# Two operand-preparation jobs moved within the steps of a seven-product expert layer

**Profile.** How to read it: one execution, slowest core, us unless ns; L and a number is a source line. 1 busy time by engine, 2 the same in 40 slices (tenths; PEclk the granted TensorE clock), 3 DMA queues, 4 the chain that set the end, 5 groups by cost and what they waited for, 6 DMA issues and landing times.

```text
span 895.9 us, 14699 instructions
## 1 busy us (share of the span) xinstructions
PE 879.8 (98%) x5362; PEld 814.6 (91%) x5362; DVE 646.4 (72%) x1254; ACT 441.7 (49%) x778; POOL 228.0 (25%) x189
## 2 busy tenths in 40 slices
PE   8999999998999999999999999999999999999998
PEld 7999999998989899989998999999999999999997
DVE  3655655687575857586677998878878878878875
ACT  5617464664442434433344764644644644654553
POOL 4644103298810349850246000000000000000000
PEclk9999999999999999999999999999999999999999
DMA  9984765432100012110024210000000000000100
GB/s 274 225 219 136 161 142 131 115 106 85 58 1 1 1 30 77 49 48 1 1 71 142 70 48 1 35 0 0 35 0 0 35 0 0 35 0 0 37 1 36
DMA packets 95541, 53.93 MB, mean 60 GB/s; under 512 B 37248, under 2 KB 86528, under 8 KB 95488
## 3 DMA queue, kind: packets, MB, share of 16 engines
q1 hardware_dynamic: 95328, 53.23, 22.1%
q10 hardware_dynamic: 160, 0.00, 0.0%
HBM read 44.96 MB, written 8.26 MB: 59 GB/s over the span
## 4 chain that ended last, share of the span: by engine, by line
PE 55%; DVE 0%; ACT 0%; issue 0%
PE bank L948 11%; PE bank L950 11%; PE bank L949 11%; PE bank L1107 7%; PE bank L1106 7%; PE bank L1105 7%; DVE sum_b L1592 0%; DVE g_lo L1625 0%; ACT out_stage L1346 0%; DVE ring L1577 0%; DVE gated L1598 0%
## 5 line engine op out<-in xcount | busy, mean ns | idle before, releaser
L948 PE MATMUL bank<-x_hi,arena 128*128 128x384 f32 x554 | 187.0, 337 | 0.0
L950 PE MATMUL bank<-x_hi,arena 128*128 128x384 f32 x554 | 186.8, 337 | 0.0
L949 PE MATMUL bank<-x_lo,arena 128*128 128x384 f32 x554 | 186.0, 336 | 0.0
L948 PE MATMUL bank<-ring,slots 128*128 128x256 f32 x504 | 144.0, 286 | 7.7 <-ACT sum_a L1263 2.9
L949 PE MATMUL bank<-ring,slots 128*128 128x256 f32 x504 | 142.5, 283 | 0.0
L950 PE MATMUL bank<-ring,slots 128*128 128x256 f32 x504 | 142.5, 283 | 0.0
L1330 ACT ACTIVATE act_a<-bank 128x384 f32<-128x384 f32 x96 | 47.2, 492 | 173.9 <-PE bank L950 173.9
L1107 PE MATMUL bank<-arena,g_lo 128*128 128x512 f32 x288 | 113.1, 393 | 0.0
L1106 PE MATMUL bank<-arena,g_hi 128*128 128x512 f32 x288 | 112.9, 392 | 0.0
L1105 PE MATMUL bank<-arena,g_hi 128*128 128x512 f32 x288 | 111.9, 388 | 0.0
L948 PEld LDWEIGHTS bank<-x_hi,arena 128*128 128x128 f32 x554 | 104.4, 188 | 4.0
(11 more groups left out here) (140 smaller groups left out, 1652.0 us busy)
## 6 DMA issues: line engine op xcount, KB each, us to landing
stage<-in_moe_w_out SPq DMA_DIRECT2D x28, 256.0 KB, 3.8
out_dram<-out_stage SPq DMA_DIRECT2D x18, 256.0 KB, 2.1
k<-in_k SPq DMA_DIRECT2D x16, 256.0 KB, 3.2
v<-in_v SPq DMA_DIRECT2D x16, 256.0 KB, 3.1
stage<-in_moe_w_in SPq DMA_DIRECT2D x16, 256.0 KB, 2.7
xy<-in_q SPq DMA_DIRECT2D x48, 72.0 KB, 2.9
stage<-in_moe_w_gate SPq DMA_DIRECT2D x12, 256.0 KB, 3.5
stage<-in_moe_w_val SPq DMA_DIRECT2D x12, 256.0 KB, 3.8
```

The costliest lines, as they stand in the source:

```text
L948: nc.tensor.matmul(ps, hi, rhs_hi, start=first, stop=False)
L949: nc.tensor.matmul(ps, hi, rhs_lo, start=False, stop=False)
L950: return nc.tensor.matmul(ps, lo, rhs_hi, start=False, stop=last)
```

**Old kernel.**

| what | value |
|---|---|
| time, median of 3 runs (lowest to highest) | 898.76 us (897.77 to 898.81) |
| profiled execution: its own time, its span | 897.63 us, 895.9 us |
| TensorE matmuls (PE) busy | 879.8 us, 98% of the span |
| VectorE (DVE) / ScalarE (ACT) / GpSimd (POOL) busy | 646.4 / 441.7 / 228.0 us |
| granted TensorE clock | 0.999 |
| the 36 seven-product steps in the trace | 199.0 to 487.0 us |

**Task.**

```python
kv  = einsum('bhsd,bhse->bhde', k, v)          # B=4, H=8, S=576, D=64
out = einsum('bhsd,bhde->bhse', q, kv)
out = out / sqrt(mean(out*out, -1) + 1e-6) * g_norm
x   = out, as 2304 tokens x 512
g   = x @ w_gate; val = x @ w_val              # 512 x 1536
x   = (g * sigmoid(g) * val) @ w_out           # 1536 x 512
h   = x @ w_in2                                # 512 x 2048
y   = (maximum(h, 0) + log1p(exp(-abs(h)))) @ w_out2
```

**Modification.** Four edits in ScalarE's program and GpSimd's program. (1) In the seven-product steps, the high parts of the weight sums (`weight_sum_highs`) no longer stand at the end of a step but right behind `keep_p1`, at steps of a table of their own. (2) `weight_highs` moves from the end of the step to the place between the early SiLU and `g7_high`; slot 3 goes from k = 23 to k = 24. (3) The eviction of the second plain chunk (`store_y(NC1 - 1)`) moves from near the end of step q = 0 to step q = 1, behind `keep_p1(1)`. (4) GpSimd's `first_x_sum(m)` for m = 2, 3, 4 waits until all seven products of the first step of the new segment are done (q = 6, 12, 24); before, it waited for those of the step ahead of it.

```diff
-HIGH7_AT = {19: 0, 20: 1, 22: 2, 23: 3, 25: 4, 26: 5, 38: 6, 39: 7, 40: 8, 42: 9, 43: 10, 44: 11}
+HIGH7_AT = {19: 0, 20: 1, 22: 2, 24: 3, 25: 4, 26: 5, 38: 6, 39: 7, 40: 8, 42: 9, 43: 10, 44: 11}
+SUM_HIGH7_AT = {20: 0, 21: 1, 24: 2, 25: 3, 26: 4, 27: 5, 39: 6, 40: 7, 41: 8, 43: 9, 44: 10, 45: 11}
...
         def first_x_sum(m):
             t2 = in_blocks(x7_sum(m, 1))
+            if m >= 2:
+                pool.wait_ge(p_done, product_count(LAST_STEP_OF_MAKE[m - 2] + 1, SEVEN - 1))
             pool.wait_ge(x_ready, X_NEEDED7[CHUNK_OF_MAKE[m]])
             wait_x7_place(m, 1)
...
         (plain steps k, ScalarE)
-            if k - 1 in HIGH7_AT:
-                weight_sum_highs(HIGH7_AT[k - 1])
+            if k in SUM_HIGH7_AT:
+                weight_sum_highs(SUM_HIGH7_AT[k])
             if k in HIGH7_AT:
                 weight_highs(HIGH7_AT[k])
         for q in range(STEPS7):
             k = PLAIN + q
             keep_p1(q)
+            if q == 1:
+                store_y(NC1 - 1)
+            if k in SUM_HIGH7_AT:
+                weight_sum_highs(SUM_HIGH7_AT[k])
             if q in HIGH2_START:
                 split_high2(HIGH2_START[q])
             silu7(q)
...
             if q in TURN_OF:
                 for i in range(3, SEVEN):
                     x7_high(TURN_OF[q], i)
+            if k in HIGH7_AT:
+                weight_highs(HIGH7_AT[k])
             g7_high(q)
             if k in EARLY_AT:
                 x7_high(*EARLY_AT[k])
             if q in HIGH2_END:
                 split_high2(HIGH2_END[q])
-            if q == 0:
-                store_y(NC1 - 1)
             for c in range(2):
                 if q == (c + 1) * SEG:
                     empty_acc(c, q - 1, lambda t: half_y[c][t][:, :])
             if q == 4 * SEG:
                 empty_acc_turned(2, q - 1, CHUNK7[3])
-            if k - 1 in HIGH7_AT:
-                weight_sum_highs(HIGH7_AT[k - 1])
-            if k in HIGH7_AT:
-                weight_highs(HIGH7_AT[k])
```

**Effect.** The kernel now needs 0.57% less time.

| | before | after |
|---|---|---|
| time, median of 6 runs each | 898.56 us | 893.31 us |
| lowest to highest | 897.77 to 898.83 | 892.39 to 894.26 |
| ratio, 95% interval | | 0.9943 (0.993 to 0.9955) |
| profiled execution: its own time, span | 897.63, 895.9 us | 893.67, 891.9 us |
| seven-product steps, first to last matmul | 288.0 us | 283.1 us |

The kernel is 5.25 us faster. Forecast were 6.8 us and 892.0 us. The seven-product steps shrank by 4.9 us in the two profiles, so they hold nearly all of it. The two spans differ by only 4.0 us, because in the changed kernel's profile these steps start 0.9 us later; from 9 to 12 us from its start TensorE's granted clock was 0.50, where in the profile of the kernel before it was 1.00.

A forecast was written before the change was run, and what follows sets the result against it. TensorE, busy for 98% of the span, was taken to set the end. Saving 2.9 us of ScalarE waits and 4.2 us of VectorE waits, less 0.3 us added, gave 6.8 us, so 892.0 us, range 890.0 to 895.2.

The forecast's parts named there:

- TensorE sets the end, so its waits are the account: Whole span: TensorE is busy 98% at an undisturbed clock, so the gain is its seven-product-step waits removed less those added.
- The VectorE waits at the changes all go: Changes after steps 5, 11 and 23: holding GpSimd back clears waits of 1.3, 1.3 and 1.6 us, 4.2 us in all.
- ScalarE's waits for P1, 2.9 us, all go: Four places where TensorE waits for the copy of P1: moving ScalarE's work behind the copy saves 2.9 us.
- The 0.8 and 1.8 us of steps 0 and 1: TensorE's waits for the copy of P1, 0.8 us in step 0 and 1.8 in step 1, counted as saved.
- the two of 0.2 us: TensorE's waits for the copy of P1 in two steps with weight work, 0.2 us each, counted as saved.
- The room that the prediction counted for the moved work: Later in the step ScalarE idles about 2 us before each SiLU and 1.4 us before g's high part.
- A wait is worth its idle time: Seven-product steps: savings were counted as the profile's idle times, 2.9 us for ScalarE and 4.2 us for VectorE.
- The change adds 0.3 us: Step 1: sums' high parts end about 1 us after SiLU could start; VectorE 0.2 to 0.3 us late for P4.
- its way to a slower kernel: Steps 16, 17, 19, 20: ScalarE waits up to 2.5 us for GpSimd's sums before SiLU; 901 us, slower chance 0.02.
- when the operand is needed: GpSimd's held-back next x operand, first change of chunk: it isn't needed before step 8.

**Why the prediction was right in its direction and range, and where its sum was off.**

The kernel is 5.25 us faster (ratio 0.9943), where 6.8 us were forecast. The main cause is that GpSimd's next x operand no longer runs while VectorE makes the low parts at a change of chunk: with that hold alone the kernel took 895.3 us against 899.17, and TensorE's wait on VectorE at the three changes, 4.2 us of idle time, was gone. The moves in ScalarE's program alone gave 897.43 against 899.17 us: they took away TensorE's waits for ScalarE's copy of product P1 out of its bank, which must be done before P2 is written there, and added new ones.

**TensorE sets the end, so its waits are the account: right.** In the two profiles the seven-product steps shrank by 4.9 us, from 288.0 to 283.1, and TensorE's losses in them by 4.6 us, from 11.3 to 6.7.

**The VectorE waits at the changes all go: right.** The reason was right too. VectorE's product of two operands in SBUF takes 0.42 us with GpSimd quiet and about 1.5 us beside it at the changes, a low part 0.74 and up to about 1.7 us. With the operand's first operation done three times, two low parts took 3.47 us instead of 2.45, each change lost some 2 us more, and the kernel 7.6 us. The Trainium skill says this of the SBUF interfaces in "GPSIMD Engine Reference", section "Specifications": GpSimd shares them with VectorE, and VectorE's instructions with two SBUF inputs contend. The traces agree, also in what the rule leaves out: VectorE's sums with one operand in PSUM took 0.41 to 0.42 us whether GpSimd worked or not.

**ScalarE's waits for P1, 2.9 us, all go: right for the whole change, half right in the reason.** The 0.8 and 1.8 us of steps 0 and 1 and the two of 0.2 us are gone. But the prediction took the eviction of the second plain chunk, which ran ahead of the copy in step 1, for part of the cost. With the eviction alone moved behind the copy the kernel took 898.05 against 899.17 us, ratio 0.9992 (0.9981 to 1.0002): ScalarE's high parts of the weight sums, which had stood behind it, then waited 1.22 us for the sums that GpSimd makes, still ahead of the copy, and the wait stayed at 1.6 us. The eviction had run in time in which ScalarE would have idled. The room that the prediction counted for the moved work, about 2 us before each SiLU, is there before the first of a step's two (1.4 to 2.3 us), but only 0.4 to 1.0 us before the second.

**A wait is worth its idle time: wrong, by a half.** The sum went by the idle times of the profile, 7.1 us of them. By the starts of neighbouring matmuls the same waits cost 10.4 us (3.1 in steps 0 and 1, 6.1 at the changes, 1.2 in the steps with weights), some 0.25 us for each of 13 waits on top of its idle time: a matmul's own time, 0.28 us, overlaps with the next one's, which starts 0.12 us later, and the idle time counts only from its end; another 0.10 us is lost at the next matmul.

**The change adds 0.3 us: the step that failed.** The 0.3 us in step 1 came, as TensorE's wait for VectorE's sum ahead of P4, though not by way of a late SiLU: VectorE was on two low parts until 210.65 us, TensorE's wait ended at 211.11, and the sums' high parts that hold SiLU up ended only at 212.4. Not foreseen were 5.5 us more:

- 2.9 us in steps 3 and 4. Behind the copy of P1 in steps 2 and 3, ScalarE waits 3.7 and 3.6 us for GpSimd's sums, and the two SiLUs stand behind that. GpSimd needs some 9.5 to 10 us for a slot of weights (the first sum of a slot starts at 207.4, 217.4 and 226.9 us), a step takes 7.8, and the high parts of the sums had stood at the step's end before. The prediction named this very chain as its way to a slower kernel, with 2.5 us of slack until the next copy of P1, but placed it in steps 16, 17, 19 and 20. In steps 16, 17, 20 and 21 ScalarE waits 0.7 and 2.4 us, within that slack, and TensorE waits for no copy of P1; the waits beyond the slack came where the prediction had not looked. With the same work in steps 2 and 3 behind the SiLUs instead, the kernel took 890.83 us (ratio 0.9916), and of the 2.9 us 0.3 were left.
- 2.6 us behind the evictions in steps 6, 12 and 24. Held back, GpSimd's operation runs beside VectorE's last products of these steps (1.05 and 1.51 us in step 6 instead of 0.42 each), the high part of g comes late, an eviction of the accumulator, 2.04 us long, follows, and the copy of P1 of the next step waits behind it. With the hold alone these waits are there too; with ScalarE's moves alone they aren't. The prediction asked only when the operand is needed, not what runs where it goes. With the three evictions behind that copy the kernel took 891.44 us (ratio 0.9919), and the 2.6 us were gone.

The two errors had opposite signs, so that 892.0 us stood close to 893.31 is in part luck: about 10.4 us were taken away and 6.0 added, counting step 1. By this account the sum should have come out 2.4 us too high (3.3 us of gain not counted, 5.7 us of cost not counted), and it was 1.6 us too high; the 0.8 us between them lie within the interval of the measured gain, 4.0 to 6.3 us. Both repairs together, the sums' high parts behind the SiLUs and the evictions behind the copy, take 888.12 us, ratio 0.9883 (0.9868 to 0.9899), and on another chip 888.43 us beside 894.08 us for the changed kernel. That version beats both kernels.

**What to carry to other kernels.**

Before work is moved on an engine that runs in order, list what it waits for itself, and put it behind what others wait for soonest; a wait for a slow producer ahead of a short, urgent operation makes that operation late, even where the engine is idle half the time. When one engine slows another through SBUF, moving it changes whom it slows: look at what runs in the new place, and what stands behind that. Count a TensorE wait from start to start of neighbouring matmuls, since its idle time left a third out here.

**What the runs showed of the hardware that was not expected.**

Behind a wait of TensorE its clock fell to half for a few microseconds, in some executions and not in others. In the profile of the kernel with the GpSimd hold alone it waits 1.8 us in step 1; this is the view of that time in stretches (us from the start, their length, busy time and instructions of PE, PEld, DVE, ACT and POOL, then the granted clock, DMA share and GB/s):

```profile
212.00:213.50 1.50, 0.25 (x2) 0.25 (x3) 0.27 (x1) 1.20 (x3) 1.50 (x3) 1.00 0.00 0
213.50:215.00 1.50, 1.50 (x9) 1.50 (x9) 1.43 (x5) 0.41 (x1) 1.50 (x2) 0.55 0.10 29
215.00:217.00 2.00, 2.00 (x12) 2.00 (x11) 0.65 (x2) 0.43 (x2) 2.00 (x2) 0.50 0.80 241
217.00:219.00 2.00, 2.00 (x10) 1.64 (x10) 1.70 (x3) 0.00 (x0) 2.00 (x4) 0.99 0.30 66
```

The granted clock is 0.50 to 0.55, which is the lower level of 1.2 GHz against 2.4 GHz, from about 214 to 217 us, and matmuls of 256 columns start 0.21 us apart instead of 0.12; it costs 1.4 us. The kernel before shows the same wait in its profile and a clock of 1.00 behind it. With GpSimd's operation done three times the clock fell three times: at 9.7 us from the start, behind step 1's wait, and behind the first change of chunk, where TensorE waits 2.7 us within 6 us; behind the second and third changes, with waits of the same size, it stayed at 1.00.

Most of the drops in the kept profiles lie near the start of the program, where TensorE waits for its first operands, and not behind the waits that this change is about. The profile of the changed kernel has one from 9 to 12 us, behind idle times of 0.59 and 0.95 us; that of the kernel with the eviction alone moved has one from 10 to 17 us, behind 0.81 and 1.02 us, and its seven-product steps start at 203.1 us instead of 199.0. Of the six profiles with a mean clock of 0.998 or less, four have their only drop there.

The scatter goes with the mean clock: over 23 runs of the kernel before on one chip, those with a mean granted clock of 0.999 or 1.0 took 897.0 to 898.22 us (one 899.41) and those with 0.996 took 900.3 to 900.76 us. Where in these runs the clock fell isn't known, since the one profile of the kernel before has no drop. The Trainium skill's "TensorE: Matmul & The Clock Gate", part 1, says that the clock is set by how busy the engine has been recently; the traces agree in that each drop stands behind a pause, but the same pause was followed by a drop in one execution and by none in another.
